# Attention, two experts' stages: one value group of the third and of the fourth pair moved one step, a third buffer for turned blocks

## What was changed

The single tile's turned blocks get a buffer of their own, `pf`, and the pairs take the two buffers `pt` by the parity of the step within the unit. The second value group of step 2's pair is no longer computed with the first but beside the first group of step 3's pair, and the second group of step 3's pair beside the single tile's only group. So TensorE's step FULL has one group where it had two, step 0 of the next unit two as before, and step 1 two where it had one. The output copies on ScalarE follow: one slot for step 2, two slots each for step 3 and FULL. In all there are as many matmuls, transposes and copies as before.

```diff
--- before.py
+++ after.py
@@ -44,6 +44,7 @@
 TAIL = SEQ - 4 * P
 QR, KR, TR = 0, 4, 8
 FULL = MID
+HELD = FULL - 2
 STEPS = MID + 1
 US = 2 * STEPS
 UT = 2 * QT
@@ -178,6 +179,7 @@
             ex = [sb(f"ex{i}", [P, SEQ]) for i in range(2)]
             pr = [sb(f"pr{i}", [P, 2 * SEQ]) for i in range(2)]
             pt = [sb(f"pt{i}", [P, 9, P]) for i in range(2)]
+            pf = sb("pf", [P, 9, P])
             ov = [sb(f"ov{i}", [P, QT, DH + 1]) for i in range(2)]
             den = [sb(f"den{i}", [P, QT]) for i in range(2)]
             rec = [sb(f"rec{i}", [P, QT]) for i in range(2)]
@@ -354,6 +356,10 @@
 
             return (0, SEQ) if j % 2 == 0 else (SEQ, 0)
 
+        def pt_of(j):
+
+            return pf if j % STEPS == FULL else pt[j % STEPS % 2]
+
         def own_blocks(j, t):
 
             return 5 * (t ^ (j % 2)) if tiles_in(j) == 2 else 0
@@ -876,24 +882,34 @@
             pe.wait_ge(s_t0, 32)
             prep(front[:, 1, :], 0, TR, 1).then_inc(s_tt, 1)
 
+            def groups_of(j):
+
+                b = j // STEPS
+                lo0, lo1 = ([(kb, 6 * a + kb) for kb in range(4)] + [(8, 6 * a + 4)] for a in range(2))
+                hi0, hi1 = ([(8, 6 * a + 5)] + [(4 + kb, 6 * a + kb) for kb in range(4)] for a in range(2))
+                if j % STEPS == FULL:
+                    return [(lo0, lo1)]
+                return [(lo0, lo0), (hi1, hi1)] if j % 2 == 0 else [(hi0, hi0), (lo1, lo1)]
+
+            def value_group(j, c, to, slot):
+
+                halves = groups_of(j)[c]
+                for n in range(5):
+                    for half in range(2):
+                        lo = half * HALF
+                        p, v = halves[half][n]
+                        last = pe.matmul(ob(to, slot, lo, lo + HALF), pt_of(j)[:, p, half_at(p, lo):half_at(p, lo) + HALF], vv[j // STEPS][:, v, :],
+                                         start=n == 0, stop=n == 4)
+                return last
+
             def values(j, to):
 
-                bp, i, _ = at(j)
-                lo0, lo1 = ([(kb, 6 * b + kb) for kb in range(4)] + [(8, 6 * b + 4)] for b in range(2))
-                hi0, hi1 = ([(8, 6 * b + 5)] + [(4 + kb, 6 * b + kb) for kb in range(4)] for b in range(2))
-                if i == FULL:
-                    groups = [(0, (lo0, lo1))]
-                elif j % 2 == 0:
-                    groups = [(0, (lo0, lo0)), (1, (hi1, hi1))]
-                else:
-                    groups = [(0, (hi0, hi0)), (1, (lo1, lo1))]
-                for c, halves in groups:
-                    for n in range(5):
-                        for half in range(2):
-                            lo = half * HALF
-                            p, v = halves[half][n]
-                            last = pe.matmul(ob(to, c, lo, lo + HALF), pt[j % 2][:, p, half_at(p, lo):half_at(p, lo) + HALF], vv[bp][:, v, :],
-                                             start=n == 0, stop=n == 4)
+                i = j % STEPS
+                if i > HELD:
+                    value_group(j - 1, 1, to, 1)
+                last = value_group(j, 0, to, 0)
+                if i < HELD:
+                    last = value_group(j, 1, to, 1)
                 return last
 
             def scores(h, j, zero_h, last):
@@ -1415,27 +1431,28 @@
 
             def pair_blocks(j, n):
 
-                act.copy(pt[j % 2][:, 8, :].rearrange("p (c m) -> p c m", c=2), blks(n)).then_inc(s_blk, 1)
+                act.copy(pt_of(j)[:, 8, :].rearrange("p (c m) -> p c m", c=2), blks(n)).then_inc(s_blk, 1)
 
             def outputs(h, j, src):
 
                 bp, i, _ = at(j)
                 if i == 0 and not (isinstance(h, int) and h == 0):
                     act.wait_ge(s_norm, 3 * (2 * h + bp - 1))
-                if i == FULL:
-                    act.copy(ov[bp][:, MID, :], ob(src, 0)).then_inc(s_ov, 1)
+                if i == HELD:
+                    act.copy(ov[bp][:, i, :], ob(src, 0)).then_inc(s_ov, 1)
                 else:
-                    act.copy(ov[bp][:, i:i + STEPS + 1:STEPS, :], src[:, O0:O0 + 2 * (DH + 1)].rearrange("p (c d) -> p c d", c=2)).then_inc(s_ov, 1)
+                    step = STEPS if i < HELD else STEPS - 1
+                    act.copy(ov[bp][:, i:i + step + 1:step, :], src[:, O0:O0 + 2 * (DH + 1)].rearrange("p (c d) -> p c d", c=2)).then_inc(s_ov, 1)
 
             def evacuate(j, n, t):
 
                 to = own_turned(j, t)
-                return act.copy(pt[j % 2][:, to:to + 4, half_of(0)], in_blocks(turned(n, t, 0, to)))
+                return act.copy(pt_of(j)[:, to:to + 4, half_of(0)], in_blocks(turned(n, t, 0, to)))
 
             def evacuate_high(j):
 
                 k = 4 * tiles_in(j)
-                return act.copy(pt[j % 2][:, 0:k, half_of(1)], in_blocks(TURN[:, 0:k * HALF]))
+                return act.copy(pt_of(j)[:, 0:k, half_of(1)], in_blocks(TURN[:, 0:k * HALF]))
 
             def step(h, j, zero_h, last=False):
                 n = US * h + j
```

## The program it belongs to

```python
scores = scale * np.matmul(q, k.transpose(0, 1, 3, 2))
thresh = np.max(scores, axis=-1, keepdims=True) - tau
scores = np.where(scores >= thresh, scores, -1000000000.0)
scores = scores - np.max(scores, axis=-1, keepdims=True)
attn = np.exp(scores)
attn = attn / (np.sum(attn, axis=-1, keepdims=True) + 1e-09)
x = np.matmul(attn, v)
...
h = np.maximum(xe @ w1[e], 0.0)
out[mask] = gate_w[mask, None] * (h @ w2[e])
...
h = np.maximum(x @ w1[e], 0.0)
out += p[:, e:e + 1] * (h @ w2[e])
```

## Where the time went without the edit

| | before |
|---|---|
| time, median of 3 runs | 1355.97 us (1354.82 to 1358.17) |
| the profiled execution's own time | 1354.95 us |
| span of that execution | 1353.2 us |
| TensorE (PE) busy | 1338.0 us, 99% |
| weight loads (PEld) busy | 1173.0 us, 87% |
| VectorE (DVE) busy | 978.6 us, 72% |
| ScalarE (ACT) busy | 689.8 us, 51% |
| GpSimd (POOL) busy | 181.5 us, 13% |
| 62 to 93 us: PE, DVE, ACT busy of 31 us | 30.37, 26.58, 26.76 us |
| 62 to 93 us: granted TensorE clock | 1.00 |

### One profiled run, no edit

One profiled execution on the slowest core, in us unless ns is written; L12 is line 12 of the kernel. 1 busy time (PEld: TensorE's weight loads), 2 busy tenths in 40 slices (PEclk: granted clock), 3 DMA queues, 4 the chain that ended last, 5 costly groups with the idle time before them and its releaser, 6 DMA issues.

```text
span 1353.2 us, 30119 instructions
## 1 busy us (share of the span) xinstructions
PE 1338.0 (99%) x11096; PEld 1173.0 (87%) x11096; DVE 978.6 (72%) x1483; ACT 689.8 (51%) x1273; POOL 181.5 (13%) x330
## 2 busy tenths in 40 slices
PE   8999999999999999999999999999999999999999
PEld 6777777778888888899899898989898989989897
DVE  7888888857777877898584848766575788475662
ACT  7888888846666666564241426233232444142330
POOL 3222222222222122511000000200000020000000
PEclk9999999989999999999999999999999999999999
DMA  4333333129988899823111121413121231122111
GB/s 98 78 74 72 72 72 72 35 68 364 314 280 276 278 301 302 290 79 110 63 63 62 62 82 59 160 44 119 42 88 62 78 110 63 62 63 77 46 63 47
DMA packets 170312, 160.72 MB, mean 119 GB/s; under 512 B 89824, under 2 KB 122944, under 8 KB 170240
## 3 DMA queue, kind: packets, MB, share of 16 engines
q1 hardware_dynamic: 163216, 140.65, 33.3%
q0 software_dynamic: 5824, 18.83, 3.9%
q10 hardware_dynamic: 1200, 0.26, 0.1%
HBM read 143.58 MB, written 16.12 MB: 118 GB/s over the span
## 4 chain that ended last, share of the span: by engine, by line
PE 94%; DVE 3%; ACT 1%; issue 1%; DMA 0%; POOL 0%; DVEq 0%; ACTq 0%; POOLq 0%
PE front L1327 6%; PE front L1326 6%; PE front L1325 6%; PE back L1255 6%; PE back L1257 6%; PE back L1256 6%; PE back L895 6%; PE front L1196 3%; PE front L1197 3%; PE front L1195 3%; PE back L1326 3%; PE back L1327 3%; PE back L1325 3%; PE front L922 3%; PE front L1257 2%; PE front L1255 2%
## 5 line engine op out<-in xcount | busy, mean ns | idle before, releaser
L1255 PE MATMUL back<-x2h,w1h 128*128 128x384 f32 x480 | 160.8, 335 | 0.2 <-DVE two L2093 0.2
L1257 PE MATMUL back<-x2h,w1l 128*128 128x384 f32 x480 | 160.6, 334 | 0.0
L1256 PE MATMUL back<-x2l,w1h 128*128 128x384 f32 x480 | 160.5, 334 | 0.0
L1327 PE MATMUL front<-dn_h,h2l 128*128 128x512 f32 x368 | 143.6, 390 | 0.0
L1326 PE MATMUL front<-dn_l,h2h 128*128 128x512 f32 x368 | 143.5, 390 | 0.0
L1325 PE MATMUL front<-dn_h,h2h 128*128 128x512 f32 x368 | 143.4, 390 | 0.0
L1653 ACT COPY one<-front 128x384 f32<-128x384 f32 x48 | 22.6, 470 | 206.8 <-PE front L1257 206.8
L850 POOL DMA_INDIRECT out<-rows,out_i x15 | 20.0, 1333 | 698.2 <-DVE rows L2085 696.3
L895 PE MATMUL back<-vv,pt 128*64 128x65 f32 x2860 | 100.8, 224 | 0.1
L1968 DVE TENSOR_TENSOR w1l<-w1r,w1h 128x1024 fp32r<-128x1024 f32 x84 | 97.5, 1216 | 0.0
L1588 ACT CAST w1h<-w1r 128x1024 fp32r<-128x1024 f32 x84 | 82.3, 1048 | 27.0 <-DVE w1r L1958 27.0
(11 more groups left out here) (321 smaller groups left out, 3682.1 us busy)
## 6 DMA issues: line engine op xcount, KB each, us to landing
early<-in_moe_w SPq DMA_DIRECT2D x64, 512.0 KB, 5.9
ring<-in_moe_w SPq DMA_DIRECT2D x64, 512.0 KB, 6.2
w1r<-in_moe_w SPq DMA_DIRECT2D x48, 512.0 KB, 3.7
dn_r<-in_moe_w SPq DMA_DIRECT2D x48, 512.0 KB, 5.3
tokens_x<-x_nat SPq DMA_DIRECT2D x16, 288.0 KB, 4.4
vv<-in_v SPq DMA_DIRECT2D x32, 128.0 KB, 2.3
raw<-in_k SPq DMA_DIRECT2D x30, 128.0 KB, 2.7
raw<-in_q SPq DMA_DIRECT2D x30, 128.0 KB, 2.6
```

The costliest lines, as they stand in the source:

```text
L1255: pe.matmul(to[:, 0:CH], w1h[:, w, kk, fs], x2h[:, x, kk, :], start=start and kk == 0, stop=False, skip_group_check=not start)
L1256: pe.matmul(to[:, 0:CH], w1h[:, w, kk, fs], x2l[:, x, kk, :], start=False, stop=False, skip_group_check=not start)
L1257: last = pe.matmul(to[:, 0:CH], w1l[:, w, kk, fs], x2h[:, x, kk, :], start=False, stop=kk == 1, skip_group_check=not start)
L1327: last = pe.matmul(to, h2l[:, f, ts], w2_block(dn_h, f), start=False, stop=n == KF - 1)
```

## Timing with the edit

Change in run time: +0.19%.

The change makes the kernel slightly slower: 1357.33 us (median of 12 runs) against 1355.20 us (12 runs of the kernel before on the same chip), 2.1 us more by the medians; the ratio on record is 1.0019, with a 95% interval of 1.0010 to 1.0028. The profiled execution after took 1359.80 us with a span of 1358.1 us, against 1354.95 us and 1353.2 us. Some executions of either kernel (by their times 5 of 12 after and 1 of 12 before, the profiled one after among them) begin about 3 us more slowly, so stretches of the trace are compared here and not the two spans; without those executions the medians are 1357.04 and 1355.09 us.

A forecast was written before the change was run, and what follows sets the result against it. It took TensorE as nearly full in attention, with only step 2's wait to fill. Per unit 0.15 us won and 0.17 us paid made about nothing; with at most 1 us from overlaps, 1355.2 us, range 1350.5 to 1358.5 us.

The forecast's parts named there:

- step 2 waits 0.42 us for ScalarE: Attention, step 2 of each unit: scores take 1.19 us between parts against 0.77; 6.7 us over 16 units can be won.
- step 2 comes late all the same, by 0.17 us: Step 2 of each unit: the group moved into step 1 takes 0.59 us, covers the 0.42 us and delays step 2 0.17 us.
- FULL's shortening by 0.59 us yields 0.15 us in each unit: FULL to step 0: scores' second part waits for ScalarE's copy, so starts at 138.58 instead of 138.73; only 0.15 us comes through.
- The sum "about nothing" per unit: Each attention unit: 0.15 us won against 0.17 us paid; the output copies of steps 0 and 2 also cancel.
- gain "from overlaps": No place named: at most 1 us of gain expected from overlaps that the prediction did not resolve.
- The slower rival: FULL not shortened at all, step 2 still 0.17 us later: 16 x 0.17 = 2.7 us, 1358.7 us; no own chance given.
- The faster rival: ScalarE's chain in FULL follows the earlier TensorE, the whole wait goes: 1349.3 us; faster by over 0.3% had chance 0.2.

The follow-up runs named there:

- FULL's chain cut: The change, plus most of VectorE's tails work left out from the second head on and ScalarE's copy for step 0 put first in FULL: 1352.48 us, ratio 0.9976.

## Review

### Why the prediction went wrong, and what in it was right

The forecast was about no change, leaning to a small gain (1355.2 us, from the 1355.97 us known then); the kernel became slower, 1357.33 us against 1355.20 us by the medians. The main cause: the moved value group fills TensorE's wait in step 2, but the single-tile step FULL, from which it is taken and whose own work on TensorE shrinks by 0.59 us, gets shorter by only 0.08 us a unit, because step 0's scores wait there for ScalarE and VectorE. So the fifteen units between the first and the last single-tile step take 247.09 us instead of 246.38. After the last unit the held group has nothing left to hide it, and attention's end takes 7.89 us instead of 7.26. With no group held, the third buffer alone took 1355.73 us against 1355.66 us for the kernel before; with the last unit alone put back, the end took 7.27 us again and the kernel 1356.42 us. The traces place 1.34 us of the loss; the rest is not placed.

- **That step 2 waits 0.42 us for ScalarE and a group in step 1 covers it: right.** After the change step 2's scores run through in 0.75 us from their first to their second part where they took 1.19.
- **That step 2 comes late all the same, by 0.17 us: right, in mechanism and size.** From the second part of step 0's scores to that of step 2 it was 6.40 us before and is 6.58 us after, 0.19 us more in the mean of fifteen units.
- **That FULL's shortening by 0.59 us yields 0.15 us in each unit, because ScalarE's copy of FULL holds step 0: the mechanism right, the size wrong, and this is the step that failed in the loop.** The 0.15 us was read from one unit. There the stretch from FULL's scores to step 0's second part went from 4.39 to 4.23 us, 0.16 us as forecast. But only five of the fifteen units began step 0 so late; in the other ten the stretch was 4.23 to 4.27 us already before the change, with step 0 close behind ScalarE's copy, so that next to nothing was left to win. The mean is 0.08 us, half of the term, and over fifteen units the missing part is about 1 us. The text also named one chain where there are two: VectorE's copies of the next unit's tails (the last 64 columns of its queries and keys) end only 0.35 us before step 0's first scores start, and TensorE idles 0.43 us for them. With most of VectorE's work on the tails left out and ScalarE's copy that step 0 waits for put first, the kernel took 1352.48 us; with the first alone two units took 33.01 us against 33.03, with the second alone 32.70, with both 32.33. ScalarE's copy was the tighter gate, the tails stand close behind it.
- **The sum "about nothing" per unit, and nothing but units in it: the second step that failed.** 0.08 us won, 0.19 us paid and 0.06 us regained between step 2 and the next FULL make 0.05 us more per unit, 0.71 us in the loop by the trace. The prediction multiplied by the units and did not follow the last one to its end, where a group moved two steps later is a group after everything else: +0.63 us, a term that it put at nothing without a reason.
- **Up to 1 us of gain "from overlaps": the size came by luck.** The forecast had no row for it. The 0.06 us regained per unit are 0.9 us over fifteen units; what makes them was not tried.
- **The slower rival, that FULL is not shortened at all (1358.7 us), came nearer than the forecast.** In most units next to nothing came through, and the measured time lies between the two.
- **The faster rival, that the chain in FULL follows and the whole wait goes (1349.3 us), fell.** Moving the group from step 0 instead of FULL, which had the same effect on step 2, gave 1357.68 us, and the wait stood in step 1. Even with FULL's chains shortened the loop took 242.65 us, 3.7 us less than before, not 6.7.

The page showed TensorE busy for 99%, and the timeline's row for step 2 before the change gave 0.27 us idle where the starts gave 0.42 us. The Trainium skill, "Perfetto Trace Analysis", section "Identifying the Most-Contended Engine", says that matmul busy time is a poor measure of how near a kernel is to its limit, because matmuls are pipelined. This trace agrees: with TensorE busy for 99%, 0.42 us were still lost in step 2 of the unit read, and the starts showed it.

### What to carry to other kernels

When work is shifted between the steps of a loop to fill a wait, look at the step it is taken from first: it gets shorter only if every other engine's chain through it has that much slack, and a row without a wait says only that the chain came in time, not by how much. Find the end of each such chain and compare it with the start that depends on it; chains that tie must be cut together. Do this in several passes of the loop, not in one: a gain read from one may be there in that one alone. Then follow the last pass of the loop: whatever is deferred comes out at its end with nothing beside it.

### What the runs showed of the hardware that was not expected

In three of the eight traces (of the change, of the last unit as before and of the buffer alone) the first score matmuls took nearly twice as long as in the other five. The change's profile, and that of the run with FULL's chain cut:

```profile
6.75 0.98 PE L938 MATMUL front<-kt,qt 64*128 64x384 f32 x1 [0.80 <-DVE kt L1763]
...
14.84 0.59 PE L938 MATMUL front<-kt,qt 64*128 64x384 f32 x1 [0.21 <-ACT pt L1450]
```

```profile
6.75 0.56 PE L938 MATMUL front<-kt,qt 64*128 64x384 f32 x1 [0.80 <-DVE kt L1763]
```

Both reach the first scores at 6.75 us, after warm-up matmuls from 1.10 us on, transposes and 0.80 us of waiting; in one the same matmul takes 0.98 us, in the other 0.56. The first FULL scores then come at 22.30 and 19.54 us. The clock records kept in the traces fit this: the first one, at the full 2.4 GHz, begins at 14.01 us in the change's trace, and at 17.07 and 17.05 us in the two others; in the remaining five it begins between 4.07 and 6.64 us. At 14.84 us the matmul of the change's trace takes 0.59 us. Before its first record a trace holds no word on the clock, and the table of windows prints 1.00 there all the same, for 0 to 7 and 7 to 14 us of the change too; this 1.00 is no measurement. That the lower level, 1.2 GHz, held until then follows from the durations and the time of the first record; no record shows it. The Trainium skill, "TensorE: Matmul & The Clock Gate", Part 1, says that the number of matmuls at the lower clock at a kernel's start varies between runs of one kernel. These traces, one of each kernel, agree as far as they go; whether the change has a part in how late the clock rises is not shown.
